# The router's logits of a chunk: one burst of products, or one tile of 128 tokens at a time

## The edit

The logits of a chunk are four groups of products, one for each tile of 128 tokens. Before, all four run one after the other behind `output(0)`. After, `logits` takes the tiles to do as an argument: tile 0 runs between `hidden(2)` and `output(0)`, tile 1 behind `output(0)`, tile 2 between `hidden(3)` and `output(1)`, and tile 3 behind `output(1)`. The semaphore `logits_done`, on which `choose` waits, is raised with the last tile. The logits of the last chunk, at the start of the expert layer, stay one burst.

```diff
-            def logits(c, last=False):
+            def logits(c, last=False, tiles=None):
                 pe.wait_ge(x2_out, KC * c + KC)
-                for t in range(row_tiles(last)):
+                tiles = range(row_tiles(last)) if tiles is None else tiles
+                for t in tiles:
                     for kk in range(KC):
                         mm = pe.matmul(route_ps[0:RT, 16 * t:16 * t + NE + 1], (rest_t if last else x2_t)[:, kk, RT * t:RT * t + RT],
                                        w_route[:, kk, :], start=(kk == 0), stop=(kk == KC - 1), skip_group_check=True)
-                mm.then_inc(logits_done, 1)
+                if tiles[-1] == row_tiles(last) - 1:
+                    mm.then_inc(logits_done, 1)
...
                 for f in range(FT):
                     if not (first and f == 0):
                         hidden(c, f, first, last)
+                    if not first and f in (2, 3):
+                        logits(c - 1, tiles=(2 * f - 4,))
                     if f >= 2:
                         output(c, f - 2, first, last)
                     if not first:
-                        if f == 2:
-                            logits(c - 1)
+                        if f in (2, 3):
+                            logits(c - 1, tiles=(2 * f - 3,))
                         if 3 <= f < 3 + NR:
                             turn_rows(c - 1, f - 3)
```

## What the kernel has to compute

```python
# x: 2304 tokens x 512, from a block-causal attention
h = x @ w_in                      # 512 -> 2048
x = (h - tanh(h)) @ w_out         # 2048 -> 512
skip_score = x @ w_skip           # one number for each token
xc = x[skip_score > 0]
logits = xc @ w_gate              # 512 -> 8 experts
e_idx = argmax(logits, axis=1)
gate_w = softmax(logits)[e_idx]
out = x                           # tokens with skip_score <= 0
for e in range(8):
    y[e_idx == e] = gate_w * (relu(xc @ w1[e]) @ w2[e])
out[skip_score > 0] = xc + y
```

## The kernel as it stood

| what | value |
|---|---|
| time, median of 3 runs | 818.54 us (815.25 to 820.29) |
| time of the profiled execution | 817.64 us |
| its span | 816.0 us |
| its mean granted TensorE clock | 0.994 |
| PE (TensorE matmul) busy | 796.6 us, 98% of the span |
| PEld (its weight load) busy | 623.4 us, 76% |
| DVE (VectorE) busy | 434.6 us, 53% |
| ACT (ScalarE) busy | 303.7 us, 37% |
| POOL (GpSimd) busy | 251.2 us, 31% |

### One profiled run, no edit

The page is one execution under the profiler, slowest core; times in us unless marked ns, Lnnn a source line. Parts: engine busy times, 40 slices in busy tenths (PEclk is TensorE's granted clock), DMA queues, the critical chain, the costliest instruction groups (busy, mean ns, idle before and its releaser), DMA issues.

```text
span 816.0 us, 14983 instructions
## 1 busy us (share of the span) xinstructions
PE 796.6 (98%) x4744; PEld 623.4 (76%) x4745; DVE 434.6 (53%) x1026; ACT 303.7 (37%) x750; POOL 251.2 (31%) x307
## 2 busy tenths in 40 slices
PE   5999999999999999999999999999999999999996
PEld 3556555556888888888888888888998888888885
DVE  4878788786343324334333343324467656656653
ACT  3777677674101211103111121112216245645642
POOL 4766767667850000100010000100031333233333
PEclk9999999999999999999999999999999999999999
DMA  9243444421310001000010001000154176665664
GB/s 182 69 112 85 99 103 115 113 57 40 104 53 0 1 1 52 1 0 1 15 37 0 0 0 39 14 1 0 41 124 160 58 256 196 221 199 173 210 208 141
DMA packets 82722, 66.90 MB, mean 82 GB/s; under 512 B 62682, under 2 KB 62682, under 8 KB 82672
## 3 DMA queue, kind: packets, MB, share of 16 engines
q1 hardware_dynamic: 77728, 60.56, 25.7%
q0 software_dynamic: 3760, 5.38, 1.9%
q10 hardware_dynamic: 1184, 0.30, 0.2%
HBM read 60.59 MB, written 8.83 MB: 85 GB/s over the span
## 4 chain that ended last, share of the span: by engine, by line
PE 78%; DMA 11%; issue 5%; POOL 2%; DVE 2%; POOLq 1%; ACT 0%; ACTq 0%; DVEq 0%
PE psum L1289 45%; PE psum L1259 6%; PE psum L1237 6%; PE psum L1208 6%; DMA xg<-out_dram,rec_next 5%; DMA out_dram<-y_rows,rec_now 4%; PE psum L1456 3%; PE psum L1193 3%; PE psum L1481 2%; PE psum L1374 2%; PE psum L1461 1%; PE psum L1486 1%; PE psum L1382 1%; DMA xg_third<-out_dram,rec_early 1%; DMA lists<-rec,slot_i 1%
## 5 line engine op out<-in xcount | busy, mean ns | idle before, releaser
L1033 DVE TENSOR_TENSOR g<-psum,g 128x512 f32<-128x512 f32 (+1 forms) x80 | 51.1, 638 | 246.2 <-ACT g L755 246.1
L755 ACT ACTIVATE g<-psum 128x512 f32<-128x512 f32 (+1 forms) x80 | 44.5, 556 | 322.4 <-PE psum L1289 320.3
L541 POOL DMA_INDIRECT lists<-rec,slot_i x18 | 18.5, 1025 | 355.0 <-DVE slot_i L967 351.0
L1289 PE MATMUL psum<-g_hi,wo_hi 128*128 128x512 f32 (+1 forms) x320 | 118.1, 369 | 0.4 <-DVE g_lo L1037 0.3
L1289 PE MATMUL psum<-g_hi,wo_lo 128*128 128x512 f32 (+1 forms) x320 | 117.8, 368 | 0.0
L1289 PE MATMUL psum<-g_lo,wo_hi 128*128 128x512 f32 (+1 forms) x320 | 117.7, 368 | 0.0
L516 POOL TENSOR_SCALAR probs<-probs,row_inv 128x384 f32<-128x384 f32 (+2 forms) x96 | 99.1, 1042 | 59.0 <-DVE row_inv L856 59.0
L1289 PE MATMUL psum<-x_hi,wi_hi 128*128 128x512 f32 x256 | 102.6, 401 | 0.0
L1289 PE MATMUL psum<-x_lo,wi_hi 128*128 128x512 f32 (+1 forms) x256 | 101.1, 395 | 0.0
L1289 PE MATMUL psum<-x_hi,wi_lo 128*128 128x512 f32 x256 | 100.8, 394 | 0.0
L658 ACT ACTIVATE probs<-psum,neg_max 128x576 f32<-128x576 f32 (+2 forms) x144 | 74.7, 527 | 21.0 <-DVE neg_max L849 17.9
(11 more groups left out here) (208 smaller groups left out, 1282.9 us busy)
## 6 DMA issues: line engine op xcount, KB each, us to landing
w_half<-in_moe_w_dram SPq DMA_DIRECT2D x64, 512.0 KB
q_rows<-in_q_dram SPq DMA_DIRECT2D x32, 144.0 KB, 3.0
out_dram<-x_rows SPq DMA_DIRECT2D x18, 256.0 KB
k_rows<-in_k_dram SPq DMA_DIRECT2D x30, 144.0 KB, 3.1
v_rows<-in_v_dram SPq DMA_DIRECT2D x32, 128.0 KB, 2.3
w_raw<-in_moe_w_in_dram SPq DMA_DIRECT2D x16, 256.0 KB, 3.4
w_raw<-in_moe_w_out_dram SPq DMA_DIRECT2D x16, 256.0 KB, 2.5
v_rows<-in_v_dram SPq DMA_DIRECT2D x32, 16.0 KB, 2.2
```

The costliest lines, as they stand in the source:

```text
L1033: dve.tensor_tensor(g_f, h_at(f, first, last), g_f, ALU.subtract).then_inc(g_done, 1)
L1289: mm = pe.matmul(dst, w, m, start=(first and n == 0), stop=(last and n == 2), skip_group_check=True)
```

## Timing with the edit

The edit saved 0.59% of the run time.

The changed kernel takes 813.68 us (median of 13 executions) against 817.94 us for the kernel before, measured beside it (13 executions). The ratio is 0.9941, with a 95% interval of 0.9919 to 0.9963: about 4.8 us less by the ratio (4.3 by the two medians), and at least 3. It is within 1%, and a real gain.

What follows compares the result with a forecast made beforehand. The prediction took TensorE to bound the dense chunks where the change acts. Clock recovery of -3.2 us and seams of +1.1 us gave -2.1 us, so 818.5 becomes 816.4 us, range 814.0 to 819.5.

Steps and rivals of the forecast that it cites:

- TensorE alone sets the time there: In the dense chunks, where the change acts, only TensorE's own time counts; its work stays 32 matmul records per chunk.
- The burst of few columns pulls the clock down, and cut into pieces it does not: Behind logits bursts of 9-column matmuls part runs at 1.2, not 2.4 GHz; pieces of about 0.87 us should avoid it.
- The clock gives back 3.2 us: Behind two bursts, 24 matmuls taking 7.16 and 7.20 us should take 5.60 each, giving back about 3.2 us.
- The seams cost 1.1 us: Three added seams in each of four chunks, 0.08 to 0.1 us each: 12 seams, about 1.1 us.
- The sum: Over the whole kernel, -3.2 us from the clock and +1.1 us of seams: -2.1 us, from 818.5 to 816.4 us.
- The later signal to VectorE costs nothing: At the choice, the last tile ends about where VectorE becomes free; rank sums come two blocks later: estimated cost zero.
- The other side: Cut products still drop the clock in all four chunks, 4 x 1.6 us plus seams: about 823 us; no separate chance given.

## Afterwards

### Why the prediction was right in its mechanism and too small in its size

**The cause.** The change gains because TensorE's clock no longer falls from 2.4 to 1.2 GHz in the dense chunks. In the kernel before, the four bursts of narrow products (32 matmul records of 9 columns, 3.47 us) were followed, in most chunks, by some microseconds at half clock, while TensorE was the engine that sets the time. Lost clock time (span times one minus the mean granted clock) was 7.4 us in the mean of 86 executions before and 1.8 us in 23 after. The same burst, left whole and in its place but with 126 columns in each matmul, gave a ratio of 0.9941 and a clock of 0.998, just what the change gave; moved ahead of the first output with its 9 columns, it gave 1.0008 and a clock of 0.991. So it is the narrow products in one stretch, and not where they stand. Why a stretch of few columns lets the clock fall while the profile counts the engine as busy, no run here shows.

**TensorE alone sets the time there: right.** Its work stayed the same, and it was busy for 269.9 of the 270 us from 290 to 560 us in the profiles of both kernels.

**The burst of few columns pulls the clock down, and cut into pieces it does not: right.** The prediction took this from two stretches behind a burst in which 24 matmuls took 7.2 us in place of 5.6, at a granted clock of 0.62. After the change no such stretch is left. The Trainium skill, "TensorE: Matmul & The Clock Gate", section "What's actually happening", says that the chip passes the clock at half or full rate by how busy TensorE has lately been. The two levels agree with the traces: full matmuls start 0.43 us apart in a fall and 0.23 us apart outside one. That the clock would fall because TensorE had little to do does not agree with what the profile counts as busy: it counted 3.48 of 3.48 us in the window of the first burst, and the clock was 0.62 in the one behind it.

**The clock gives back 3.2 us: this step failed.** It counted the falls of one profiled execution, two of four, each of 1.6 us, and took them for the kernel's usual loss. That profile had a mean clock of 0.994; only 27 of 86 executions reach this, and the median is 0.9905. A second profile of the same kernel had three falls, two of them longer ones that began inside the burst, and lost 7.7 us to them. The term measures 7.4 - 1.8, or 5.6 us of lost clock time, in the mean over both chips (7.1 - 1.8, or 5.3, on the second alone). In time that is between 4.3 us, at the 0.77 us for 1 us that the 86 executions show, and the full 5.6; either way well over 3.2. A sign of it was in the three times that were known: 815.25 to 820.29 us for a program whose work is the same each time, a spread about as large as three falls.

**The seams cost 1.1 us: too much.** The chain that ended last gives the distance from the full blocks of one chunk to those of the next (first the kernel before in its second profile, then in its first, last the kernel after; start us, us, what):

```profile
324.50 51.71 PE psum L1289 x228
417.79 51.71 PE psum L1289 x228
...
418.31 51.72 PE psum L1289 x228
511.59 49.01 PE psum L1289 x216
...
322.28 51.71 PE psum L1289 x228
415.72 51.70 PE psum L1289 x228
509.10 49.00 PE psum L1289 x216
```

A chunk without a fall takes 93.29 and 93.28 us before, and 93.44 and 93.38 after, so three extra seams cost 0.10 to 0.15 us. In the short last chunk they cost nothing: from the 216 matmuls to the same 24 behind the routing it is 71.26 us before and 71.19 after. All in all that is about 0.3 us in place of 1.1. The prediction priced the late start of the second matmul behind a seam (0.09 us each) and left out that a short piece between full blocks is quicker than its share of the burst: 0.81 us, not 0.87.

**The sum.** With the two terms as measured it is -5.6 + 0.3, or -5.3 us, where the prediction had -3.2 + 1.1, or -2.1. The measured ratios, 0.9941 and 0.9953 on two occasions, mean -4.8 and -3.9 us. The rest fits the 86 executions, over which one microsecond of lost clock time costs 0.77 us of time: 5.6 x 0.77 - 0.3 is 4.0 us. Why the slope is under 1 is open. A part of it shows in the second profile of the kernel before: the lost clock time of the windows at and behind its bursts adds up to 8.4 us, and the falls cost 7.7. That the gain is given back where TensorE waits for transfers behind the dense blocks is not shown. The two first profiles look like it: the last chunk's blocks came 2.56 us earlier after the change (the same 24 matmuls began at 580.29 in place of 582.85 us), but the first expert product only 1.37 us earlier (619.70 in place of 621.07 us), behind a gather of the first tokens that took 6.33 us in place of 5.62. The other profiles do not bear it out. From those 24 matmuls to the first expert product it took 37.33 us with the whole burst at 126 columns, where nothing fell; it was 38.22 and 37.48 us in the two profiles of the kernel before, and 39.41 and 38.47 in the two of the changed kernel, with a gather of 4.57 us in the second.

**The later signal to VectorE costs nothing: right.** In the profile after, the last tile ended at 303.56 us, and VectorE, busy with its split, took up the choice only at 305.29; in the last chunk it waited 1.49 us for the last tile, and TensorE was not held up. With the whole burst of 126 columns behind the second output VectorE waited 1.00 us for it in each full chunk, and the kernel took 814.07 us, a ratio of 0.9935.

**The other side** (the pieces still let the clock fall, 823 us) did not come. It was a real risk, though: with three tiles in one piece of 2.58 us the gain was all but gone (ratio 0.9993, interval 0.997 to 1.0016, clock 0.993), and with two tiles in a piece, about 1.7 us, it was all there (0.9911 and 0.994 in two measurements).

### What to carry to other kernels

Where TensorE sets the time, look at the granted clock behind every stretch of narrow matmuls, even one in which the engine counts as fully busy; cut such a stretch into short pieces between full blocks, or give its matmuls more columns if their weight loads set their pace anyway. Before pricing such a loss from one profile, compare that execution's mean clock and time with the spread of the other executions: a loss that comes and goes is sized by its mean over many.

### What the runs showed of the hardware that was not expected

- The clock fell with TensorE busy without a gap, as the profile counts it (3.48 of 3.48 us in the window of a burst). With whole bursts of as many records and nearly the same duration, mean clocks and times were 0.991 and 819 to 820 us with 9 columns, 0.995 and 816.2 us with 36, and 0.998 and 814.1 us with 126.
- Cutting works unevenly: pieces of two tiles (1.69 us) held the clock as well as pieces of one (0.79 us; 0.998 both), pieces of three tiles (2.58 us) did not (0.993).
- Which bursts are followed by a fall changes from one execution to the next, and so does the length of a fall: behind a burst the 24 full-width matmuls took 5.60, about 7.2 or 8.38 us. The Trainium skill, "TensorE: Matmul & The Clock Gate", section "What's actually happening", notes that the number of slow matmuls at the start of one kernel varies from run to run; here that scatter is the larger part of the 10 us between the fastest and slowest of the 86 executions.
- In a row of matmuls with a weight load each, 126 columns cost hardly more than 9: 32 records in 3.57 against 3.47 us, with the weight load counted as busy throughout in both. That the weight loads set the pace there is the likely reading.
